# Small attention products in five places of a turn instead of six, and a ring of four for the masked scores

## The chip, the core and the metric

The kernel runs on one core of a Trainium2 chip. The metric is the time of one execution in device microseconds, given as the median of three runs. A core has five engines that run beside each other, each through its own instructions in order: TensorE (PE in the profile, its weight loads PEld), VectorE (DVE), ScalarE (ACT), GpSimd (POOL) and SyncE (SP, which here issues transfers). They wait for each other by semaphores.

## What is computed

A recurrent attention (delta rule), whose output, tokens by 384, goes through a gated dense layer and then through a layer of eight experts of which each token takes one:

```
for t in range(S):                          # 768 steps, 4 x 8 heads of 48
    y[:, :, t] = einsum('bhd,bhde->bhe', q[:, :, t], state)
    v_old = einsum('bhde,bhd->bhe', state, kt)
    state = state + bt * einsum('bhd,bhe->bhde', kt, vt - v_old)
...
h = ((x @ w1) * (x @ w2)) @ w3              # 3072 tokens, 384 -> 1024 -> 1024
x = h @ w_out                               # 1024 -> 384
...
e_idx = argmax(x @ w_gate + modality_bias[modality_id])
out[e_idx == e] = gate_w * (relu(x @ w1[e]) @ w2[e])
```

## The kernel before

**Units, turns and places.** The steps are cut into 24 units: six chunks of 128 steps for each of four batches, all eight heads at once. A unit's steps are handled in two halves of 64. Within a half the recurrence is replaced by the inverse of a 64 x 64 triangular matrix per head, built by doubling; the halves and chunks are joined by the running `state`. TensorE goes through turns u = -1 to 30. Turn u holds some steps of unit u, some of unit u-1 and the preparation of unit u+1. Between these small products (64 x 64 tiles and the like) stand six *dense pieces*, `dense(u, 0)` to `dense(u, 5)`. From turn 6 on a dense piece is a 24th part of the dense layer for one group of 512 tokens (`piece_of`): sixteen pieces `up` of nine products (128x512) and eight pieces `down` of twelve (128x392). The first piece of a group stands at place 2 of turns 6, 10, 14, 18, 22 and 26. In turns 1 to 5 a dense piece is a part of folding `w3` and `w_out` into one matrix (two or three products, `fold`), in turn 0 of `w_gate` and `w_out` (`logit_columns`). The order is written out by hand: each engine has a function `turn(u)` that calls its parts in the order in which they stand, and nothing else moves them.

**A unit's chain.** Keys are scaled (`square` on GpSimd, `sums` on VectorE, `root` on ScalarE, `inverse_lengths` on VectorE, `normalise` on GpSimd), transposed (`key_transposes`, copied by `take_kT`), and multiplied with themselves and with q (`scores`). VectorE masks the scores into `am` (`take_scores`), GpSimd makes the first level of the inverse out of that (`first_level`: nm, inv, nm, inv for the two sides, then am and nm), VectorE transposes it (`turn_first`). Then come `first_pair` and `next_pair` for levels 2 to 5. After each, ScalarE copies the two halves (`take_right`, `take_x`), VectorE masks and transposes the right one (`pick_part`: L940, L947), and that is the next pair's operand. `last_left`, `whole_t`, `whole_x`, `errors` and `final` refine the inverse, with a copy by ScalarE or VectorE after each (`last_part`, `take_whole_t`, `take_whole_x`, `take_error`, `take_T`, which makes `xfin`).

**A step of the state.** Step d = u-1 joins the first half of unit d with the second half of unit d-1: `past_values` (keys times state), `take_rest` on VectorE (adds v into `rest`), `told_values` (xfin times rest), `take_told` on ScalarE (L723 before, into `told`), `questions` (q times state), `answers` (told times am) and `changes` (told times kb), then `take_change` on VectorE (new state) and `take_y` on ScalarE (output), which SyncE sends into `xT` in pieces. When the four units of a group are sent, ScalarE and VectorE split x into two parts (`split_x`: L755, L1014) for the group's dense pieces.

**Dense pieces on the other engines.** After an `up` piece with w=0 ScalarE copies the product (`take_a`: asb, L760), after w=1 VectorE multiplies (`multiply`: asb, L1020), ScalarE copies that as the upper part (`upper_h`: hr, L766), VectorE makes the lower part (`lower_h`: hr, L1025). These calls stand in `dense(u, at)` of the engine concerned, so in its order between the attention's calls.

**Buffers.** `am` has one place for the product of unit u with its own mask and a ring of three (RING) for q times k; `ksq` (squares), `rest` and `told` are buffers of their own. `scores`, `key_transposes`, `past_values`, `questions` and the state's changes share two banks of PSUM (YS), `told_values`, `last_left` and the whole steps two others (BACK).

Stage by stage: turns 0 to 5 with little dense work, turns 6 to 25 with attention and dense pieces, the rest of the dense layer alone until about 583 us, lists and gathers until about 606 us, and the experts.

Of the kernel before, what the change touches and what calls it, by code (L numbers as in the profile page):

```python
# [16 lines left out]
P = 128  # L17
# [14 lines left out]
QRING = 4  # L32
W_SLOTS = 3
# [70 lines left out]
def program(nc, a, out):  # L104
# [19 lines left out]
    with top:  # L124
# [49 lines left out]
        ksq = sbuf(at, "ksq", [P, H, D])  # L174
# [4 lines left out]
        am = sbuf(at, "am", [P, 1 + RING, 2, HH, R])  # L179
# [8 lines left out]
        told = sbuf(at, "told", [P, H, D])  # L188
        state = sbuf(at, "state", [P, B, HH, D])
        kq = sbuf(at, "kq", [P, RING + QRING, 2, HH, R])  # L190
        at.close()
        work.close()
# [342 lines left out]
        def _(pool):  # L535
# [68 lines left out]
            def turn(u):  # L604
                if live(u):
                    first_level(u)
# [4 lines left out]
                if live(u + 1):  # L611
                    beta_keys(u + 1)
# [68 lines left out]
        def _(act):  # L681
# [36 lines left out]
            def take_told(d):  # L718

                act.wait_ge(q["told_done"], d + 1)  # L720
                since(act, q["y_done"], d)
# [97 lines left out]
            def turn(u):  # L819
                if live(u - 1):  # L820
                    take_x(u - 1, 5)
                dense(u, 0)
                if live(u - 1):
                    take_whole_t(u - 1)
                dense(u, 1)
                if live(u):
                    take_right(u, 1)
                if live(u - 1):
                    take_whole_x(u - 1)
                if live(u + 1):  # L830
                    take_kT(u + 1)
                dense(u, 2)
                if live(u):
                    take_right(u, 2)
                    take_x(u, 2)
                dense(u, 3)
                if live(u):
                    take_right(u, 3)
                    take_x(u, 3)
                dense(u, 4)  # L840
                if 0 <= u - 1 <= UNITS:
                    take_told(u - 1)
                if live(u):
                    take_right(u, 4)
                    take_x(u, 4)
# [62 lines left out]
        def _(dve):  # L908
# [16 lines left out]
            def take_scores(u, o):  # L925
# [3 lines left out]
                since(dve, q["y_done"], u - RING + 2)  # L929
                near = 1 + u % RING  # L930
# [19 lines left out]
            def last_part(u):  # L950

                dve.wait_ge(q["left_done"], u + 1)
                nc.vector.tensor_tensor(by_side(corr[:, u % 2, LV % 2]), back_heads, side_plane(R_LAST), ALU.mult
# [23 lines left out]
            def take_rest(d):  # L977
# [3 lines left out]
                since(dve, q["told_done"], d)  # L981
                if len(halves_of_step(d)) == 2:
# [167 lines left out]
            def turn(u):  # L1150
                if live(u):
                    take_scores(u, 0)
                    take_scores(u, 1)
                if live(u - 1):
                    last_part(u - 1)
                dense(u, 0)
                if 0 <= u - 1 <= UNITS:
                    take_rest(u - 1)
                if live(u):
                    turn_first(u)  # L1160
                dense(u, 1)
                if live(u):
# [620 lines left out]
```

## Time and profile before

| | us |
|---|---|
| median of 3 runs | 884.7 (884.5 to 885.63) |
| profiled execution, its own time | 885.81 |
| its span, first to last instruction | 884.1 |
| PE busy | 818.0 (93%) |
| DVE, ACT, POOL busy | 488.7, 341.0, 321.3 |
| chain that ended last | PE 80%, DVE 8%, POOL 4%, issue 3%, ACT 2% |

Times are microseconds from the start of the span. Instructions of one line that follow each other are merged in the timeline: start, length from the first start to the last end, engine, line, operation, what is written and read, how many, and in brackets the engine's idle time before with what ended it. Matmuls are pipelined: one lasts longer than the distance to the next, so places are measured from start to start. The mean granted TensorE clock is 0.973 of full speed.

### The profile page before, as it was taken

What the parts mean: (1) busy time and instruction counts of PE and PEld (TensorE: products, weight loads), DVE (VectorE), ACT (ScalarE), POOL (GpSimd) and SP (SyncE); (2) the same over time, 40 slices, a digit from 0 to 9 for tenths busy, and PEclk for the clock granted to TensorE, in tenths of its full rate; (3) what the DMA queues carried; (4) which work ended last, traced back from release to release, by engine and by line L of the source; (5) the groups of instructions that cost most, each with busy time, mean ns of one, the idle gap of its engine ahead of it and who ended that gap; (6) DMA issues with size and microseconds to landing.
All of it is one profiled execution on the core that took longest, in us unless ns stands there. A gap on an engine that the chain in (4) does not pass through costs nothing.

```text
span 884.1 us, 29661 instructions
## 1 busy us (share of the span) xinstructions
PE 818.0 (93%) x11977; PEld 670.7 (76%) x11978; DVE 488.7 (55%) x882; ACT 341.0 (39%) x630; POOL 321.3 (36%) x373
## 2 busy tenths in 40 slices
PE   4899989999999999999999999954799999999995
PEld 1555657787779777977887798843699899899894
DVE  2778777757775787578667514343653333333331
ACT  1544545545653654464555413204432222121220
POOL 6455544444444445445442008602022221221221
PEclk9999989999999999999999999976799999999998
DMA  8544412111131112122201101029211111111111
GB/s 264 154 126 115 104 29 53 42 42 41 42 90 44 42 44 78 41 46 58 70 19 35 56 14 45 1 70 356 76 47 37 45 43 37 42 36 45 45 37 31
DMA packets 55387, 58.37 MB, mean 66 GB/s; under 512 B 28392, under 2 KB 47608, under 8 KB 54368
## 3 DMA queue, kind: packets, MB, share of 16 engines
q1 hardware_dynamic: 51744, 46.16, 17.9%
q0 software_dynamic: 3520, 10.44, 3.9%
q8 instruction: 93, 1.52, 0.7%
q14 instruction: 30, 0.25, 0.1%
HBM read 42.41 MB, written 9.84 MB: 59 GB/s over the span
## 4 chain that ended last, share of the span: by engine, by line
PE 80%; DVE 8%; POOL 4%; issue 3%; ACT 2%; DMA 1%; SPq 0%; DVEq 0%; POOLq 0%; ACTq 0%
PE banks L1531 22%; PE banks L1680 13%; PE banks L1694 12%; PE banks L1549 10%; PE banks L1494 3%; PE banks L1711 2%; PE banks L1334 2%; PE banks L1380 2%; DVE xr L1014 2%; PE banks L1474 2%; PE banks L1452 2%; POOL nm L580 1%; POOL inv L584 1%; PE banks L1462 1%; PE banks L1441 1%
## 5 line engine op out<-in xcount | busy, mean ns | idle before, releaser
L1531 PE MATMUL banks<-xr,w12r 128*128 128x512 f32 x864 | 223.5, 405 | 1.3 <-DVE xr L1014 1.3
L1531 PEld LDWEIGHTS banks<-xr,w12r 128*128 128x128 f32 x864 | 156.4, 189 | 38.1 <-DVE xr L1014 3.6
L1680 PE MATMUL banks<-experts,kept 128*128 x486 | 124.6, 411 | 8.9 <-DVE experts L1265 8.1
L1680 PEld LDWEIGHTS banks<-experts,kept 128*128 128x128 f32 x486 | 92.8, 196 | 30.2 <-issue 9.6
L1694 PE MATMUL banks<-experts,kept 128*128 x624 | 115.0, 340 | 0.0
L1549 PE MATMUL banks<-kept,hr 128*128 128x392 f32 x576 | 112.1, 346 | 0.0
L1694 PEld LDWEIGHTS banks<-experts,kept 128*128 128x128 f32 x624 | 107.3, 188 | 0.0
L1549 PEld LDWEIGHTS banks<-kept,hr 128*128 128x128 f32 x576 | 100.7, 188 | 2.0
L699 ACT ACTIVATE inv<-banks 128x512 f16<-128x512 f32 x96 | 57.2, 595 | 88.6 <-PE banks L1347 46.3
L568 POOL TENSOR_TENSOR kb<-keys,beta_sb 128x384 f32<-128x384 f32 x24 | 22.7, 945 | 181.1 <-PE banks L1484 181.1
L940 DVE TENSOR_TENSOR picked<-inv,masks_sb 128x512 f16<-128x512 f16 x96 | 50.8, 530 | 58.9 <-ACT inv L699 58.2
L664 POOL DMA_INDIRECT out<-ys,index_now x26 | 26.5, 1020 | 132.3 <-DVE ys L1300 132.3
L705 ACT ACTIVATE inv<-banks 128x512 f16<-128x512 f32 x96 | 57.2, 596 | 37.4 <-PE banks L1383 37.4
L947 DVE STREAM_TRANSPOSE corr<-picked 128x512 f16<-128x512 f16 x96 | 68.3, 711 | 3.4
L894 ACT ACTIVATE kept<-banks 128x512 fp32r<-128x512 f32 x52 | 28.2, 596 | 104.6 <-PE banks L1711 104.6
L1300 DVE TENSOR_SCALAR ys<-banks,xs 128x384 f32<-128x384 f32 x26 | 16.0, 617 | 71.6 <-PE banks L1694 71.6
L1256 DVE TENSOR_SCALAR hid<-banks 128x512 f32<-128x512 f32 x27 | 18.7, 691 | 62.3 <-PE banks L1680 62.3
L877 ACT ACTIVATE hid<-banks 128x512 f32<-128x512 f32 x27 | 16.1, 597 | 90.5 <-PE banks L1680 90.5
L1494 PE MATMUL banks<-wo_x,w3T 128*128 128x392 f32 x128 | 50.1, 517 | 0.0
L1020 DVE TENSOR_TENSOR asb<-asb,banks 128x512 f32<-128x512 f32 x48 | 32.9, 685 | 30.3 <-PE banks L1531 29.9
L1287 DVE TENSOR_TENSOR kept<-banks,kept 128x512 fp32r<-128x512 f32 x52 | 33.5, 685 | 19.3 <-ACT kept L894 19.3
L760 ACT ACTIVATE asb<-banks 128x512 f32<-128x512 f32 x48 | 28.7, 597 | 37.3 <-PE banks L1531 37.3
(163 smaller groups left out, 1263.3 us busy)
## 6 DMA issues: line engine op xcount, KB each, us to landing
raw<-in_moe_w SPq DMA_DIRECT2D x6, 1536.0 KB, 7.6
kq<-in_qT SPq DMA_DIRECT2D x24, 256.0 KB, 2.7
vals<-in_v SPq DMA_DIRECT2D x25, 192.0 KB, 2.8
kept_rows<-rows SPq DMA_DIRECT2D x6, 770.0 KB, 4.8
kraw<-in_k SPq DMA_DIRECT2D x24, 192.0 KB, 2.5
w3T<-in_w3T SPq DMA_DIRECT2D x8, 512.0 KB, 4.4
w<-in_w SPq DMA_DIRECT2D x8, 384.0 KB, 3.7
xT<-yT SPq DMA_DIRECT2D x96, 32.0 KB, 1.9
```

The costliest lines, as they stand in the source:

```text
L699: nc.scalar.activation(inv[:, u % 2, 1].rearrange("p (k g) t -> p k (g t)", k=2), all_pairs(1), ACT.Copy).then_inc(right_taken[level], 1)
L705: nc.scalar.activation(inv[:, u % 2, 0].rearrange("p (k g) t -> p k (g t)", k=2), all_pairs(0), ACT.Copy).then_inc(x_taken[level], 1)
L760: nc.scalar.activation(asb[:, j % 2], psum[:, UP, :], ACT.Copy).then_inc(q["a_taken"], 1)
L940: nc.vector.tensor_tensor(picked[:], inv[:, u % 2, 1], masks[:, level - 1:level, :].to_broadcast([P, H, R]), ALU.mult).then_inc(masked[lev ...
L947: nc.vector.transpose(corr[:, u % 2, level % 2].rearrange("p g t -> p (g t)"), picked[:].rearrange("p g t -> p (g t)")).then_inc(part_read ...
L1020: nc.vector.tensor_tensor(asb[:, j % 2], asb[:, j % 2], psum[:, UP + 1, :], ALU.mult).then_inc(q["h_made"], 1)
L1287: v.tensor_tensor(hTr[:, 1, f * FT // 2:(f + 1) * FT // 2], psum[:, 2 + f, :].rearrange("p (k t) -> p k t", k=FT // 2), hTr[:, 0, f * FT / ...
L1494: last = mm(psum[:, UP + i % 2, 0:WX], w3T[:, i % W_SLOTS, k, :], wo_x[:, k, :], start=(k == 0), stop=(k == FT - 1))
L1531: last = mm(psum[:, UP + w, :], w12r[:, p, w, k, j * P:(j + 1) * P], xr[:, r, k, :], start=(k == 0 and p == r), stop=(k == KT - 1 and p == 1))
L1549: last = mm(psum[:, UP + t % 2, 0:WX], hr[:, p, j, t * P:(t + 1) * P], w34r[:, r, j, :], start=(j == 0 and p == r), stop=(j == FT - 1 and ...
L1680: last = mm(psum[:, f, :], xsr[:, w, p, k, :], experts[:, bass.ds(slot * (2 * WE) + at, FF // 2)], start=(k == 0 and p == r), stop=(k == K ...
L1694: last = mm(psum[:, 4 + w, 0:DM], hTr[:, p, k, :], experts[:, bass.ds(slot * (2 * WE) + at, DM)], start=(k == 0 and p == r), stop=(k == FT ...
```

## The change

The calls in `turn(u)` of the four engines are put in another order. On TensorE:

| before | small products | after | small products |
|---|---|---|---|
| place 0 | last_left, next_pair 5 (u-1) | place 0 | whole_t (u-1), first_pair (u) |
| 1 | past_values, whole_t (u-1) | 1 | past_values, whole_x (u-1), next_pair 2 (u) |
| 2 | key_transposes (u+1), first_pair (u), whole_x (u-1) | 2 | key_transposes (u+1), errors (u-1), next_pair 3 (u) |
| 3 | errors (u-1), next_pair 2 (u) | 3 | scores (u+1), final (u-1), next_pair 4 (u) |
| 4 | final (u-1), next_pair 3 (u) | | dense(u, 3) and dense(u, 4) together |
| 5 | told_values, next_pair 4 (u), questions, answers, changes | 4 | told_values, last_left and next_pair 5 (u), questions, answers, changes |
| end | scores (u+1), joined to the next place 0 | | |

On TensorE, the second turn of a group as it stands before, from the piece before `errors` to `changes`; L1531 is `up`, L1380 `next_pair`, L1428 `final`:

```order
L1531 MATMUL banks<-xr,w12r 128x512 x9
L1417 MATMUL banks<-inv,nm 64x64 x32
L1380 MATMUL banks<-inv,corr 64x2x64 x16
L1531 MATMUL banks<-xr,w12r 128x512 x9
L1428 MATMUL banks<-inv,corr 64x64 x16
L1380 MATMUL banks<-inv,corr 64x2x64 x16
L1531 MATMUL banks<-xr,w12r 128x512 x9
L1452 MATMUL banks<-rest,xfin 64x48 x16
L1380 MATMUL banks<-inv,corr 64x2x64 x16
L1462 MATMUL banks<-kq,state 48x64 x16
L1474 MATMUL banks<-am,told 48x64 x16
L1484 MATMUL banks<-told,kb 48x48 x16
```

The same stretch of the changed kernel, where L1534 is `up`, L1336 `scores`, L1381 `next_pair`, L1362 `last_left` and L1384 `next_pair` of level 5:

```order
L1534 MATMUL banks<-xr,w12r 128x512 x9
L1336 MATMUL banks<-kq 64x128 x16
L1430 MATMUL banks<-inv,corr 64x64 x16
L1381 MATMUL banks<-inv,corr 64x2x64 x16
L1534 MATMUL banks<-xr,w12r 128x512 x18
L1454 MATMUL banks<-rest,xfin 64x48 x16
L1362 MATMUL banks<-corr,inv 64x64 x16
L1384 MATMUL banks<-inv,corr 64x64 x16
L1465 MATMUL banks<-kq,state 48x64 x16
L1477 MATMUL banks<-am,rest 48x64 x16
L1487 MATMUL banks<-rest,kb 48x48 x16
```

Two dense pieces stand together ahead of the told values, and last_left and the pair of level 5 stand among the step's products.

On VectorE, the same turn before, from the lower part and the product of a dense piece (L1025, L1020) over `xfin` to the new state:

```order
L1025 TENSOR_TENSOR hr<-asb,hr 128x512
L1020 TENSOR_TENSOR asb<-asb,banks 128x512
L968 SCALAR_TENSOR_TENSOR xfin<-banks,inv 128x512
L940 TENSOR_TENSOR picked<-inv,masks_sb 128x512
L947 STREAM_TRANSPOSE corr<-picked 128x512
L940 TENSOR_TENSOR picked<-inv,masks_sb 128x512
L947 STREAM_TRANSPOSE corr<-picked 128x512
L1007 TENSOR_TENSOR state<-state,banks 112x384
```

And of the changed kernel, where L931 is `take_scores`, L954 `last_part` and L975 `turn_first`:

```order
L931 TENSOR_TENSOR am<-banks,mb 128x4x2x64 x2
L969 SCALAR_TENSOR_TENSOR xfin<-banks,inv 128x512
L940 TENSOR_TENSOR picked<-inv,masks_sb 128x512
L947 STREAM_TRANSPOSE corr<-picked 128x512
L1027 TENSOR_TENSOR hr<-asb,hr 128x512
L1022 TENSOR_TENSOR asb<-asb,banks 128x512
L954 TENSOR_TENSOR corr<-banks,planes_sb 128x512
L975 STREAM_TRANSPOSE corr<-inv 128x512
L1009 TENSOR_TENSOR state<-state,banks 112x384
```

The masking of the scores, xfin and the mask of level 4 now stand ahead of the lower part and the product of the same dense piece.

On GpSimd, one turn before (kb, keys, then the first level, the squares, the mask):

```order
L568 TENSOR_TENSOR kb<-keys,beta_sb 128x384
L550 TENSOR_TENSOR keys<-kraw,norm 128x8x48
L580 TENSOR_TENSOR nm<-am,planes_sb 128x256
L584 TENSOR_TENSOR inv<-nm,planes_sb 128x256
L580 TENSOR_TENSOR nm<-am,planes_sb 128x256
L584 TENSOR_TENSOR inv<-nm,planes_sb 128x256
L587 TENSOR_TENSOR am<-am,planes_sb 128x512
L591 TENSOR_TENSOR nm<-am,nm 128x512
L542 TENSOR_TENSOR ksq<-kraw 128x384
L559 TENSOR_TENSOR mb<-planes_sb,beta_sb 128x512
```

And in the changed kernel:

```order
L568 TENSOR_TENSOR kb<-keys,beta_sb 128x384
L550 TENSOR_TENSOR keys<-kraw,norm 128x8x48
L542 TENSOR_TENSOR rest<-kraw 128x384
L559 TENSOR_TENSOR mb<-planes_sb,beta_sb 128x512
L580 TENSOR_TENSOR nm<-am,planes_sb 128x256
L584 TENSOR_TENSOR inv<-nm,planes_sb 128x256
L580 TENSOR_TENSOR nm<-am,planes_sb 128x256
L584 TENSOR_TENSOR inv<-nm,planes_sb 128x256
L587 TENSOR_TENSOR am<-am,planes_sb 128x512
L591 TENSOR_TENSOR nm<-am,nm 128x512
```

The first level now follows the squares and the mask, ahead of kb and keys.

The rest of the diff, cut to its core: the ring of `am`, one buffer for `ksq`, `told` and `rest`, and the waits that go with these (`turn` here is GpSimd's; `take_told` is ScalarE's, the next three VectorE's, those from `scores` on TensorE's).

```
+ARING = 4
...
-        am = sbuf(at, "am", [P, 1 + RING, 2, HH, R])
+        am = sbuf(at, "am", [P, 1 + ARING, 2, HH, R])
+        ksq = told = rest
...
             def turn(u):
-                if live(u):
-                    first_level(u)
                 if live(u + 2):
                     square(u + 2)
                 if live(u + 1):
                     beta_mask(u + 1)
-                if live(u + 1):
+                    first_level(u + 1)
                     beta_keys(u + 1)
...
...
             def take_told(d):
+                act.wait_ge(q["left_done"], min(d + 2, UNITS))
...
             def last_part(u):
+                since(dve, q["told_taken"], u)
...
             def take_rest(d):
+                dve.wait_ge(q["summed"], min(d + 4, UNITS))
...
             def take_scores(u, o):
-                since(dve, q["y_done"], u - RING + 2)
+                since(dve, q["y_done"], u - ARING + 2)
...
             def scores(u):
-                since(pe, q["y_taken"], u - 1)
+                since(pe, q["y_taken"], u - 2)
...
             def last_left(u):
-                since(pe, q["place_ready"], ranked_by(u + 1))
...
             def whole_t(u):
+                since(pe, q["place_ready"], ranked_by(u + 1))
...
             def questions(d):
+                pe.wait_ge(q["scores_taken"], 2 * min(d + 3, UNITS))
...
-            def ranks(c):
+            def ranks(c, u):
+                pe.wait_ge(part_ready[LV], min(u + 1, UNITS))
```

## Rows read from the trace of the kernel before

**Rows 1.** Busy time of each engine in two stretches, granted clock, DMA share, GB/s.

```profile
29.00:118.20 89.20, 83.13 (x1855) 52.51 (x1844) 68.93 (x116) 44.33 (x85) 46.66 (x50) 1.00 0.40 112
140.00:181.00 41.00, 40.67 (x854) 31.69 (x853) 29.21 (x50) 20.90 (x40) 19.14 (x20) 1.00 0.18 43
```

**Rows 2.** Timeline of TensorE, a turn beside attention: start, length, engine, line.

```profile
168.80 2.32 PE L1531 MATMUL banks<-xr,w12r 128*128 128x512 f32 x9
171.05 0.45 PE L1417 MATMUL banks<-inv,nm 64*64 64x64 f16 x32
171.33 0.40 PE L1380 MATMUL banks<-inv,corr 64*64 64x128 f16 x16
171.65 2.37 PE L1531 MATMUL banks<-xr,w12r 128*128 128x512 f32 x9
173.95 0.38 PE L1428 MATMUL banks<-inv,corr 64*64 64x64 f16 x12
...
177.31 0.40 PE L1380 MATMUL banks<-inv,corr 64*64 64x128 f16 x16
177.53 0.63 PE L1462 MATMUL banks<-kq,state 48*48 48x64 f32 x32
```

**Rows 3.** Timeline of TensorE, dense pieces alone.

```profile
551.88 14.55 PE L1531 MATMUL banks<-xr,w12r 128*128 128x512 f32 x63
```

**Rows 4.** Timeline of TensorE at the start, turn 0.

```profile
13.01 1.87 PE L1503 MATMUL banks<-woT,wg 128*8 128x512 f32 x2
14.81 1.10 PE L1320 MATMUL banks<-planes_sb,keys 128*112 128x128 f32 x4
17.55 0.64 PE L1347 MATMUL banks<-nm,corr 64*64 64x64 f16 x16 [1.63 <-DVE corr L974]
```

**Rows 5.** Waits from 207 to 459 us: us in total, times, longest.

```profile
PE banks L1380 <- DVE corr L947: 1.8, 3, 0.6
PE banks L1441 <- DVE am L931: 1.1, 3, 0.5
PE banks L1531 <- DVE xr L1014: 0.6, 3, 0.2
```

**Rows 6.** Timeline before a group's start: the piece after changes, copies of x.

```profile
199.85 2.40 PE L1549 MATMUL banks<-kept,hr 128*128 128x392 f32 x12
...
206.32 1.67 ACT L755 ACTIVATE xr<-xT 128x512 fp32r<-128x512 f32 x3
```

**Rows 7.** Timeline from the scores to GpSimd's first level (L580 to L591).

```profile
202.19 1.10 PE L1334 MATMUL banks<-kq 48*64 48x128 f32 x32
...
203.36 1.29 DVE L931 TENSOR_TENSOR am<-banks,mb 128x512 f32<-128x512 f32 x2 [1.25 <-PE banks L1334]
...
206.45 0.69 POOL L584 TENSOR_TENSOR inv<-nm,planes_sb 128x256 f16<-128x256 f16 x1
```

**Rows 8.** Timeline around the told values of one turn.

```profile
320.32 0.71 DVE L947 STREAM_TRANSPOSE corr<-picked 128x512 f16<-128x512 f16 x1
...
323.97 0.68 PE L1452 MATMUL banks<-rest,xfin 64*64 64x48 f32 x32
324.08 0.60 ACT L760 ACTIVATE asb<-banks 128x512 f32<-128x512 f32 x1 [0.64 <-PE banks L1531]
...
324.72 0.49 ACT L723 ACTIVATE told<-banks 128x384 f32<-128x384 f32 x1
...
325.41 0.66 PE L1474 MATMUL banks<-am,told 64*48 64x64 f32 x32
```

**Rows 9.** GpSimd beside a mask; all masks and lower parts, shortest/median/longest ns.

```profile
315.67 1.50 POOL L591 TENSOR_TENSOR nm<-am,nm 128x512 f16<-128x512 f32 x1
...
316.66 0.79 DVE L940 TENSOR_TENSOR picked<-inv,masks_sb 128x512 f16<-128x512 f16 x1
...
L940 DVE TENSOR_TENSOR picked<-inv,masks_sb x48: 406/425/1262, 211.7 to 450.8; 128x512 f16<-128x512 f16 x48
...
L1025 DVE TENSOR_TENSOR hr<-asb,hr x24: 647/728/1133, 222.5 to 436.1; 128x512 fp32r<-128x512 f32 x24
```

More of the change, by code:

```diff
@@ L32 @@
 QRING = 4
+ARING = 4
 W_SLOTS = 3
@@ L191, in program @@
         at.close()
+        ksq = told = rest
         work.close()
@@ L839, in turn @@
                     take_x(u, 3)
+                dense(u, 2)
+                if live(u):
+                    take_right(u, 4)
+                    take_x(u, 4)
+                dense(u, 3)
                 dense(u, 4)
@@ L1151, in turn @@
                 if live(u):
[L1152 to L1155, printed above, removed]
+                    pick_part(u, 1)
                 dense(u, 0)
+                if live(u + 2):
+                    sums(u + 2)
                 if 0 <= u - 1 <= UNITS:
@@ L1159, in turn @@
                 if live(u):
-                    turn_first(u)
+                    pick_part(u, 2)
                 dense(u, 1)
-                if live(u):
-                    pick_part(u, 1)
-                if live(u + 2):
-                    sums(u + 2)
-                dense(u, 2)
                 if live(u - 1):
@@ L1169, in turn @@
                 if live(u):
-                    pick_part(u, 2)
-                dense(u, 3)
+                    pick_part(u, 3)
+                dense(u, 2)
+                if live(u + 1):
+                    take_scores(u + 1, 0)
+                    take_scores(u + 1, 1)
                 if live(u - 1):
@@ L1174, in turn @@
                 if live(u):
-                    pick_part(u, 3)
+                    pick_part(u, 4)
+                dense(u, 3)
                 dense(u, 4)
                 if live(u):
-                    pick_part(u, 4)
+                    last_part(u)
+                if live(u + 1):
+                    turn_first(u + 1)
                 if 0 <= u - 1 <= UNITS:
@@ L1605, in turn @@
                 if live(u):
-                    next_pair(u, 2)
-                dense(u, 3)
+                    next_pair(u, 3)
+                dense(u, 2)
+                if live(u + 1):
+                    scores(u + 1)
                 if live(u - 1):
@@ L1610, in turn @@
                 if live(u):
-                    next_pair(u, 3)
+                    next_pair(u, 4)
+                dense(u, 3)
                 dense(u, 4)
@@ L1615, in turn @@
                 if live(u):
-                    next_pair(u, 4)
+                    last_left(u)
+                    next_pair(u, 5)
                 if step:
```

67 lines of the change are left out of this document (30 added, 37 removed).

## The prediction

> **What bounds the kernel now.** I read the busy time by stretches first, then the TensorE timeline of one turn, then the waits. In the turns where the attention runs beside the dense layers TensorE has something to do nearly always: 40.67 of 41.0 us between 140 and 181 us [rows 1]. So there a change is worth what it takes out of TensorE's own row of work, and costs what it makes TensorE wait. In the early turns (29 to 118 us) TensorE is busy 83.1 of 89.2 us [rows 1]: some 6 us of waits are spread over five turns, and both sides count.
>
> What TensorE loses without waiting is seen between the pieces. A dense piece of nine products takes 2.25 and 2.30 us from its start to the start of the small product behind it (168.80 to 171.05, 171.65 to 173.95) [rows 2]. Where dense pieces follow each other, 63 products take 14.55 us, 2.08 us for nine [rows 3]. So a step from dense to small costs some 0.2 us. The way back costs less: the same 16 products (L1380) take 0.32 us when a dense piece follows (171.33 to 171.65) and 0.22 us when small ones follow (177.31 to 177.53) [rows 2]. Together a place where small products interrupt the dense work costs 0.3 us, whatever stands in it.
>
> **The change, part by part.**
>
> *Five places instead of six.* No product is added or taken away. In turns 1 to 24 one place of six is gone, and dense pieces 3 and 4 follow each other: 24 x 0.3 = 7.2 us gained. The lower bound is the step from dense to small alone, 24 x 0.2 = 4.8; the upper one the dearer of the two dense pieces and the way back, 24 x 0.34 = 8.2.
>
> *Turn 0.* There is little dense work in it, so its waits show. In before, two of the gate's products and the key transposes (13.01 to 15.9) run while the first inverse step waits for its chain from the scores over VectorE and GpSimd; it starts at 17.55 and still waits 1.63 [rows 4]. That chain stays, but now the first step stands directly behind the scores, and those 2.9 us of work come after it. Part of them fills the wait for the second step, which needs a copy, a mask and a transposition (0.6, 0.43 and 0.71 us by their like in rows 8 and 9). I take a loss of 2.4 us; at best 1.2, at worst 4.0, if the second step, which has lost its cover too, is waited for in full.
>
> *Turns 1 to 5.* About 1.2 us are waited per turn. Two things work against each other. The mask and transposition for the second step no longer run beside GpSimd's longest operation, 1.50 us, which today stretches that mask from 0.43 to 0.79 us and more [rows 9]; first_level now runs two dense pieces earlier. But the sum of squares now has to stand ahead of the rest (they share one buffer), with the rest and the second mask behind it, and it waits for GpSimd's square, which waits for the end of the turn before. I count +0.5 us in all; from -2 (0.4 a turn for that chain) to +2.5 (0.5 a turn saved).
>
> *Starts of groups.* At four group starts, the dense work needs x of the group just finished. From the table of waits, three such starts cost TensorE 1.8 us behind the mask (L1380 waiting for L947) and 1.1 us behind the scores' masking (L1441 for L931) [rows 5]: 1.0 us each. Both go: the second step stands before the split of x, and past_values no longer follows the scores of its own turn. In their place: ScalarE's copies of x begin 6.47 us after the changes end (199.85 to 206.32) [rows 6], as the transfers allow; the copy for the third step now stands behind these (ends some 2.1 us later, at +8.6), then mask and transposition (+9.8), and behind these the split of x on VectorE, whose first third (0.65, like the lower half) is ready at about +10.5. TensorE would be ready at +9.7 (changes to there: three dense pieces less one, and three places of 0.6, 1.0 and 1.1 us). So 0.7 us of wait stand where 1.2 stood (the 1.0, and 0.2 for x itself, 0.6 in three [rows 5]): +0.5 us each, 2.0 in all, from 0 to 3.
>
> *The chain to the told values, the place to watch.* In this chain the change costs. Told values are copied by ScalarE, in order behind two copies of the dense layer (hr and asb), and the first of these waits for VectorE's product. In before, VectorE had a place more between. Now VectorE has, from the start of the scores: masking of the scores from +1.17 for 1.29 us [rows 7], xfin (0.65, like one of that pair), mask 0.43, transposition 0.71, lower half 0.65, product 0.65 [rows 8, 9]; then ScalarE's copies of hr and a (0.6 each) and told (0.49) [rows 8]. That is 7.3 us end to end, about 6.9 with the overlap of some 0.08 us that neighbours on one engine show. TensorE needs told for the answers at +1.5 (scores, final, pair), +4.3 (2.08 and 2.25 for two pieces) and +1.44 (323.97 to 325.41 [rows 8]), 7.3 us. Undisturbed it is just in time. But first_level now runs in this stretch: its second inv starts 4.26 us after the scores (202.19 to 206.45) [rows 7], when VectorE's lower half is due (+4.4). The mask beside GpSimd took 0.79 us instead of 0.43; the lower half 1.13 at the longest instead of 0.65 [rows 9]. With the first alone told comes at 7.2, with both at 7.7: a wait of 0 or 0.4 to 0.5 us. It arises only where lower half and hr stand in it: the second and third turn of each of the four groups beside attention, eight turns. (In the first there is no lower half, in the fourth no such copies; turns 23 and 24 have no scores to mask.) I take 0.3 each, 2.4 us in all, since the two starts are within 0.2 us; the bounds are 0 and 4.
>
> The Trainium skill ("SBUF — State Buffer", Who interferes with whom) says that whichever of GpSimd and such a VectorE operation starts first keeps the shared pair of ports for its whole instruction, and the other is blocked fully. The row is milder: the mask at 316.66 ended at 317.45, 0.28 us after GpSimd's operation (315.67 + 1.50) [rows 9], not a whole 0.43. By the page both operations would lose 0.15 us more, 8 x 0.3 = 2.4 us, and the forecast would be 882.2.
>
> Nothing else moves onto the path: the waits added for shared buffers and banks (told after last_left, last_part after told, ranks after last_part) end 0.7 us or more ahead of the products that need them in my walk, save told itself, which last_left delays to where answers are due anyway (+0.88 and 0.49 against 1.44: price 0 to 0.1, in the 0.3). The ring of four lets the scores of turn u+1 be masked before the answers that still read am; without it they would wait until the turn's end. SyncE's loads of q keep some 12 us to land.
>
> **Sum.** 7.2 - 2.4 + 0.5 + 2.0 - 2.4 = 4.9 us. The expert stage behind shifts as a whole. Profiled execution: span 884.1 to 879.2, and its time 885.81 to 880.9. The median of the three timed runs is 884.7, 1.1 under the profiled one: 879.8.
>
> **Rivals.**
> 1. *Both VectorE operations blocked at their longest.* Mask 1.26 instead of 0.43, lower half 1.13 instead of 0.65 [rows 9]: told 1.3 us later than undisturbed, 8.2 against 7.3, 0.9 us in eight turns. The term is 7.4 instead of 2.4: 884.8, no change. For it: first_level is a row of operations without gaps. Against it: the medians, 0.43 and 0.73.
> 2. *The early turns pay (slower).* There a dense piece covers 1.5 us, not 2.25. If the chain square, sums, rest, mask, third step is late, every one of turns 1 to 5 loses 1.5 us more than today, 7.5, and turn 0 its 4.0: 7.2 + 2.0 - 2.4 - 7.5 - 4.0 = -4.7, 889.4. It decides from a loss of 6.8 us in turns 0 to 5 on. Against it: that stretch waits 6 us today, and it would have to double.
> 3. *The pieces side by side gain nothing* (dense piece 4 waits for its bank or its operand, so that it starts no sooner): 0 instead of 7.2, 887.0. Against it: rows 3 holds such neighbours with the same waits.
> 4. *More than forecast*: no wait for told, turn 0 loses 1.2, the early turns gain 2.5: 7.2 - 1.2 + 2.5 + 2.0 = 10.5, 874.2.
>
> **How the numbers follow.** Forecast (876.7 to 882.8) 0.5, rival 1 0.16, rival 2 0.10, rival 3 0.07, rival 4 0.17. About 0.2% (1.8 us) is what a measurement of this kernel can tell from no change. Faster: forecast and rival 4, less 0.03 of the forecast whose bad ends reach no change, 0.64; same: rival 1 and that 0.03, 0.19; slower: rivals 2 and 3, 0.17. The range for eight in ten reaches from rival 4's edge to just short of rival 3: 874.5 to 886.3.
>
> **What would show it.** Right: in a middle turn TensorE's timeline has 18 dense products in a row, about 4.3 us up to the next small one; a turn of the second stage lasts some 20.0 us, not 20.3; L1380's waits for L947 at group starts are gone. Told chain: a wait of the answers for ScalarE's told of up to 0.5 us, in two turns of four; over 0.8 means rival 1. Turn 0: the first fold product starts 1 to 4 us later than 29.0. Wrong: the second group's dense work (209.9 in before) not at least 1 us earlier, which is rival 2, or 18 products that take 4.5 us, rival 3.

## The result, and the profile after

The changed kernel takes 881.32 us (median of six runs, 879.18 to 882.57) beside 885.41 of the kernel before on the same chip: medians 4.1 us apart. The ratio of the comparison, 0.9945 with an interval of 0.9931 to 0.9958, makes some 4.9 us. A second comparison on another occasion gave 0.9975 (0.9961 to 0.9988), 2.2 us. The forecast was 4.9 us. The two results differ by more than their intervals; a part of that lies in the expert stage behind the last dense product, which the change doesn't touch: it took 299.6 us in one trace of the changed kernel and 301.5 in the other, 300.9 in that of before, and between 299.5 and 301.9 in the others shown here. So the traces are compared below up to the last dense product: 583.24 us before, 579.89 and 580.17 after, a gain of 3.35 and 3.07 us, short of the forecast by 1.6 to 1.8 us.

Where it came from is read in two parts. *Up to the told values of step 5* (135.75 us before, 135.50 and 134.79 after) little is won. *From there to the last dense product* it is 447.5 us before, 444.4 and 445.4 after.

The timeline of TensorE answers [rows 2]: both dense pieces now stand together.

```profile
235.75 0.36 PE L1430 MATMUL banks<-inv,corr 64*64 64x64 f16 x12
...
236.33 4.37 PE L1534 MATMUL banks<-xr,w12r 128*128 128x512 f32 x18
240.63 0.68 PE L1454 MATMUL banks<-rest,xfin 64*64 64x48 f32 x32
```

18 products take 4.30 us from their start to that of the told values, where two pieces took 2.25 and 2.30 with a small step between. That is the gain. The waits of TensorE from 132 us to the end of the dense work (us in total, times, longest) show what stood against it. Those of before are [rows 5], which end at 459 us; up to the end of its dense work they add up to 4.4 us, with these two lines in it:

```profile
PE banks L1531 <- DVE xr L1014: 1.0, 4, 0.4
PE banks L1474 <- ACT told L723: 0.5, 2, 0.3
```

The changed kernel:

```profile
PE banks L1487 <- issue: 3.2, 3, 1.2
PE banks L1552 <- issue: 1.2, 1, 1.2
PE banks L1381 <- DVE corr L947: 1.1, 4, 0.3
PE banks L1477 <- ACT rest L722: 0.9, 3, 0.4
PE banks L1534 <- DVE xr L1016: 0.8, 4, 0.2
```

L1380 of before is L1381 here, L1531 is L1534, and the told values now lie in the buffer named rest. The waits for the mask and for x are shorter, those for the masked scores are gone, and the told values are waited for 0.9 us in all (0.5 of it in the last two steps, as before). But the first two lines, 4.4 us, are new: TensorE stands still in the middle of the changes (L1487) or behind them, and nothing that the profile shows is being waited for. Here is one, in the timeline:

```profile
177.67 0.56 PE L1487 MATMUL banks<-rest,kb 64*48 64x48 f32 x29
179.18 0.29 PE L1487 MATMUL banks<-rest,kb 64*48 64x48 f32 x3 [0.95 <-issue]
179.40 0.96 PE L1534 MATMUL banks<-xr,w12r 128*128 128x512 f32 x3
```

In the row of busy times from 140 to 181 us this one stop is seen as well: TensorE was busy 40.67 us there [rows 1], and now is 0.83 less with nearly as many products (854 and 852).

```profile
140.00:181.00 41.00, 39.84 (x852) 31.63 (x851) 28.93 (x50) 21.04 (x40) 19.94 (x21) 1.00 0.18 43
```

At the start, the timeline that answers [rows 4] (a bracket is the idle time ahead of the work, and what ended it):

```profile
17.83 0.63 PE L1349 MATMUL banks<-nm,corr 64*64 64x64 f16 x16 [4.54 <-DVE corr L975]
20.56 0.64 PE L1381 MATMUL banks<-inv,corr 64*64 64x128 f16 x16 [2.10 <-DVE corr L947]
...
33.43 0.93 PE L1497 MATMUL banks<-wo_x,w3T 128*128 128x392 f32 x2
```

The first step waits 4.54 us instead of 1.63, the second 2.10, and the first fold product starts at 33.43 instead of 29.00. From 33 to 132 us the waits are these:

```profile
PE banks L1322 <- DVE rest L985: 3.9, 3, 1.8
PE banks L1322 <- DVE rest L992: 1.3, 1, 1.3
PE banks L1406 <- ACT inv L709: 0.7, 1, 0.7
PE banks L1381 <- DVE corr L947: 0.6, 2, 0.4
PE banks L1497 <- issue: 0.4, 1, 0.4
```

Most of it, 5.2 us, is the key transposes (L1322) waiting for the rest. That stands on VectorE behind the sum of squares (L913), and that waits for GpSimd's square (the second line: how long VectorE sat idle before the sum, and how often):

```profile
L913 DVE TENSOR_REDUCE norm<-rest x1: 553/553/553, 37.5 to 37.5; 128x8 f32<-128x384 f32 x1
...
  POOL rest L542: 1.8, 1
```

### The profile page after: what moved, and what is told of

The parts are those of the page before. It is cut to its first block, busy times and chain, and to the rows that moved or that the text cites. A ratio compares the mean times of both kernels' runs of the same rounds, so it can differ in the third digit from the quotient of the medians.

```text
span 879.5 us, 29715 instructions
## 1 busy us (share of the span) xinstructions
PE 807.0 (92%) x11977; PEld 670.8 (76%) x11978; DVE 476.4 (54%) x882; ACT 340.6 (39%) x630; POOL 323.1 (37%) x373
## 4 chain that ended last, share of the span: by engine, by line
PE 82%; DVE 5%; issue 4%; ACT 3%; POOL 3%; DMA 1%; SPq 0%; DVEq 0%; POOLq 0%; ACTq 0%
PE banks L1534 23%; PE banks L1684 13%; PE banks L1698 12%; PE banks L1552 11%; PE banks L1497 3%; PE banks L1336 3%; PE banks L1715 2%; PE banks L1381 2%; PE banks L1477 2%; PE banks L1454 2%; PE banks L1465 1%; PE banks L1664 1%; PE banks L1487 1%; PE banks L1322 1%; DVE corr L947 1%
## 5 line engine op out<-in xcount | busy, mean ns | idle before, releaser
L1534 PE MATMUL banks<-xr,w12r 128*128 128x512 f32 x864 | 216.7, 401 | 0.8 <-DVE xr L1016 0.8
L1534 PEld LDWEIGHTS banks<-xr,w12r 128*128 128x128 f32 x864 | 157.7, 189 | 36.6 <-issue 1.6
L580 POOL TENSOR_TENSOR nm<-am,planes_sb 128x256 f16<-128x256 f32 x48 | 38.5, 803 | 194.2 <-DVE xfin L969 185.2
L940 DVE TENSOR_TENSOR picked<-inv,masks_sb 128x512 f16<-128x512 f16 x96 | 48.6, 506 | 21.6 <-ACT inv L697 21.1
L765 ACT ACTIVATE hr<-asb 128x512 fp32r<-128x512 f32 x48 | 30.4, 632 | 58.2 <-DVE asb L1022 58.2
L931 DVE TENSOR_TENSOR am<-banks,mb 128x512 f32<-128x512 f32 x48 | 30.9, 686 | 26.1 <-PE banks L1336 25.9
```

Source lines behind the costliest of these rows:

```text
L580: nc.gpsimd.tensor_tensor(nm[:, u % 2, 0, heads], am[:, 0, o], plane64(R_ID, HH), ALU.subtract).then_inc(q["rounded"], 1)
L931: nc.vector.tensor_tensor(am[:, 0:near + 1:near, o].rearrange("p w j t -> p j w t"), psum[:, YS + o, :].rearrange("p (j w t) -> p j w t", ...
L940: nc.vector.tensor_tensor(picked[:], inv[:, u % 2, 1], masks[:, level - 1:level, :].to_broadcast([P, H, R]), ALU.mult).then_inc(masked[lev ...
L1534: last = mm(psum[:, UP + w, :], w12r[:, p, w, k, j * P:(j + 1) * P], xr[:, r, k, :], start=(k == 0 and p == r), stop=(k == KT - 1 and p == 1))
```

## The experiments

**Do the unexplained stops repeat?** The changed kernel once more, unaltered.

> The changed kernel as it is, a second time, for its trace. In its first trace TensorE stands still for 0.4 to 1.2 us at five points inside runs of small products (118.98, 179.18, 222.56, 408.35, 450.50 us), 4.8 us in all, where nothing that the profile shows is waited for; in the kernel before there were two such points, 1.4 us. Theory A, they belong to the program (where its instructions lie when they are fetched): the same products stand still again, 4.8 us within 0.5, and the time is 881.3 within 1. Theory B, they are accidents of one execution: other points or fewer, a sum between 0 and 3 us, and the time differs by as much. The expert stage behind the dense layers, 1.25 us shorter in the first trace than before though no line of it changed, is shorter again by A-like causes, or by 0 within 0.5 if that was an accident.

They repeat at the same products: 0.95, 1.32, 1.21 and 1.87 us, in front of records 6849, 8641, 16577 and 18369 of TensorE's instructions in the trace (products, weight loads and waits counted together), which all leave 193 when divided by 256, as do the stops of before (records 2497, 2753 and 5825). The waits of the second trace, where those of the first are 3.2 and 1.2:

```profile
PE banks L1487 <- issue: 3.5, 3, 1.3
PE banks L1552 <- issue: 1.9, 1, 1.9
```

Theory A holds in place; the sizes vary (5.4 us after 4.4). The time, 883.53, is outside my 881.3 within 1: the expert stage took 1.9 us longer, so its gain in the first trace came from no line of the change.

**Six places again.** One part of the change undone.

```diff
                 final(u - 1)
+                dense(u, 3)
                 if live(u):
                     next_pair(u, 4)
-                dense(u, 3)
                 dense(u, 4)
```

(and likewise on ScalarE and VectorE.)

> One part of the change undone: the fourth inverse step (its two copies and its mask with it) stands again between dense pieces 3 and 4, so that there are six places a turn; all else is as in the changed kernel. My theory (a place costs 0.3 us of TensorE, whatever stands in it): 24 x 0.3 = 7.2 us slower than the changed kernel, 888.5, some 0.3% slower than before, and a middle turn of 20.3 us where the changed kernel has 20.0. Rival (what the two pieces win together is lost again in waits for the told values, since VectorE and ScalarE have a place less there): 3 us or less slower than the changed kernel, about 884.

897.18 us, ratio 1.0143 (1.0126 to 1.0160) to before: some 14 to 15 us slower than the changed kernel, twice what I expected. Most turns are longer by some 0.35 us (0.1 to 0.6), which is near the price that I took. The rest sits in few turns. In one of the two longest, the timeline of TensorE reads:

```profile
317.93 0.39 PE L1406 MATMUL banks<-inv,corr 64*64 64x64 f16 x16 [1.69 <-ACT inv L709]
318.65 0.64 PE L1381 MATMUL banks<-inv,corr 64*64 64x128 f16 x16 [0.33 <-DVE corr L947]
319.22 3.36 PE L1534 MATMUL banks<-xr,w12r 128*128 128x512 f32 x9
```

The fourth mask, one piece later, pushes the routing's row of small VectorE operations behind it, then the state's update, then ScalarE's queue, in which the copy for whole_x stands last. 2.0 us are waited, and then nine products take 3.36 us instead of 2.34: the granted clock of that turn is 0.93 where it is 1.00 in the changed kernel. The other one waits 2.1 us in the same way, at a clock of 1.00. So the early fourth mask is part of the gain in its own right, which the sum didn't have. The split between price and waits is by turns, not by a run of its own.

**The gate's products ahead in turn 0.**

```diff
-            return {1: (0,), 2: (1, 2), 3: (3,), 4: (4, 5)}.get(at, ()) if u == 0 else ()
+            return {(-1, 5): (0, 1), (0, 0): (2,), (0, 1): (3,), (0, 3): (4,), (0, 4): (5,)}.get((u, at), ())
```

> Turn 0 gets a cover back: the six products of the gate stand a place or two earlier, two of them ahead of the first inverse step and one between it and the second, where the changed kernel waits 4.54 and 2.10 us. My theory (turn 0 lost 3.6 us because its work stands behind its waits): the waits there fall by 2.8 us, the third inverse step waits about 1 us more, and the first fold product starts at 31.2 instead of 33.43; the time is 2.0 us shorter than the changed kernel's, 879.3. Rival (GpSimd's chain sets the early turns, from its 8 us row of first_level, products and square): the fold starts earlier but the second group's dense work does not (210.7 within 0.4), and the time gains 0.5 us or less.

882.29 us, ratio 0.9964 (0.9950 to 0.9979); not told apart from the changed kernel. The waits went where I had expected and more came behind them; the first fold starts at 33.41. First the timeline of TensorE, then the row of the stretch 28 to 34 us (length, busy times of TensorE, weight load, VectorE, ScalarE and GpSimd, granted clock, DMA share, GB/s):

```profile
17.84 0.63 PE L1349 MATMUL banks<-nm,corr 64*64 64x64 f16 x16
...
24.32 0.42 PE L1381 MATMUL banks<-inv,corr 64*64 64x128 f16 x16 [1.80 <-DVE corr L947]
...
26.64 0.64 PE L1381 MATMUL banks<-inv,corr 64*64 64x128 f16 x16 [1.03 <-DVE corr L947]
27.21 3.58 PE L1506 MATMUL banks<-woT,wg 128*8 128x512 f32 x4
```

```profile
28.00:34.00 6.00, 5.89 (x77) 3.13 (x76) 2.92 (x7) 2.18 (x5) 5.63 (x7) 0.50 0.87 245
```

The third step came no sooner (24.32, in both), because its mask stands behind the sum of squares; and after these waits the clock was granted at 0.50, the lower level, so that the last four products of the gate took 3.58 us, where four take 1.88 in the kernel with all three edits below.

**The squares in a buffer of their own**, in units 0 to 7, and their sum behind the second mask again.

```diff
+            own = rows[:, 0:1, 0:DM].rearrange("p o (h e) -> p (o h) e", h=H)
+            return own if u < OWN else ksq[:]
...
-                dve.wait_ge(q["summed"], min(d + 4, UNITS))
+                if d + 3 >= OWN:
+                    dve.wait_ge(q["summed"], min(d + 4, UNITS))
```

> In units 0 to 7 the squares go to a buffer that is free until group 0's rows are written, so that the rest no longer waits for the sums of squares, and the sums stand behind the second mask on VectorE again; later units as in the changed kernel. In the changed kernel the key transposes wait for the rest 1.33, 0.40, 1.80 and 1.68 us in turns 1 to 5, 5.2 us. My theory (the shared buffer makes those waits, the chain square, sums, rest): they go, and the time is 3.5 us shorter than the changed kernel's, 877.8, with the second group's dense work near 207.5 instead of 210.67. Rival (the next in line is late as well, the third inverse step or the sum of squares itself by way of the normalised keys): a gain of 1 us or less, with new waits of 4 us in turns 1 to 5.

879.25 us, ratio 0.9941 (0.9920 to 0.9962), 3 us below the changed kernel of the same comparison. The last dense product comes at 578.15 instead of 580.17, the told values of step 0 at 43.8 instead of 46.1. The waits of the key transposes fall from 5.2 to 2.8 us (1.68 of it for unit 8, which still shares, and 1.11 in turn 4, where nothing is shared any more). So the shared buffer, with the place of the sum that goes with it, makes 2.4 us of these waits, and 2.0 of them reach the last dense product. The second group's dense work begins at 208.43, not at 207.5: the wait for unit 8 was missing from my expectation.

**The instructions moved along.** 144 more waits, 72 instructions, ahead of TensorE's first turn; in the changed kernel, in the one before, and with two of the edits above.

```diff
+            for _ in range(145):
                 pe.wait_ge(q["const_in"], 64)
```

> The changed kernel with 144 more waits ahead of TensorE's first turn, on a semaphore that is already there, 72 instructions that do nothing, so that all later ones lie 72 further on. In two traces of the changed kernel TensorE stands still at the same four products, 4.4 and 5.4 us in all; in the trace's records these lie 256 apart or multiples of it (records 6849, 8641, 16577, 18369), and there the last 256 records were used up in 2.2 us, all inside the run told to changes. Theory A (instructions are fetched 256 at a time, and one portion used up in such a run is too short for the next): with 72 more, no boundary lies at the end of such a run in turns 5 to 22; the four stops go, and the time is 4.5 us shorter than the changed kernel's 883, 878.5. Theory B (the stops belong to these products: a bank, a semaphore, the transfers at that time): they stay where they are, time as the changed kernel's within 1.

> The same 72 instructions ahead of TensorE's first turn in the kernel before, whose trace has three such stops (0.95, 0.48 and 0.15 us, 1.6 in all). Theory A: they go, at most one of 0.2 stays, and the time is 1.5 us shorter than before, 884. Between this and the shifted changed kernel the change is then worth what it does apart from the place of its instructions: 5.5 us (3.2 by the first traces up to the end of the dense layers, and 4.4 less 1.6 of stops, less some waits that the time given back meets). Theory B: no change within 1 us, and 3 us between the two.

> The squares in a buffer of their own for units 0 to 10 instead of 0 to 7 (in the earlier run the last wait of the key transposes, 1.65 us in turn 6, was that of unit 8, which shares the buffer again), with the 72 instructions. My theory: that wait goes as well and with it part of the stretch at half clock behind it (124 to 128 us), 2.0 us less than square_apart's 879.25, and the four stops go, 4.5 us: 873. Rival (at group 0's start x and the folds are late in any case, so that the wait only changes its name): 875.

> As the last one, and the gate's products a place or two earlier. In the run with these alone the waits of turn 0 fell by 4.5 us at the first inverse step and 1.2 at the second, but rose by 1.5 and 1.0 at the third and fourth, since the sum of squares held up the third mask, and the clock fell to half at 24 us, so that four of the gate's products took 3.58 us instead of 1.9. My theory: without the sum ahead of it the third step comes 1 us earlier, the clock stays up for longer, and turn 0 ends 1.5 us earlier than with the squares apart alone: 871.5. Rival (the clock falls all the same): no change to the last one within 0.7 us.

All four times missed: ratios 1.0018 (1.0004 to 1.0031), 1.0109 (1.0090 to 1.0128), 0.9980 (0.9968 to 0.9992) and 0.9955 (0.9940 to 0.9969). The edit had a cost that I had overlooked: each of these instructions takes 0.107 us, and they stood behind a semaphore that comes only at 6.35 us, so that the first product slid from 9.4 to 14.4 us. Behind that the traces still answer. In the shifted changed kernel the four stops are gone, and from the told values of step 5 to the last dense product it takes 441.5 us instead of 445.4. It has new ones early (0.98, 1.31 and 0.27 us), again at records that leave 193. In the kernel before, the shift made that stretch longer, 450.2 instead of 447.5, with five small stops of 0.2 to 0.5 us, 1.6 in all where it had 0.15; of the other 1.2, 0.4 are longer waits for the masked scores (1.5 for 1.1), and the rest I have not found. So the place of the instructions matters to before too, and between the two shifted kernels the change is worth 7.7 us (medians 895.23 and 887.52), where I had expected 5.5. The last two differ by the gate's products alone: 1.2 us at the last dense product (581.51 and 580.30).

**The same at no cost**: 24 instructions on a semaphore that is set at 1 us; again alone, with the squares apart (now units 0 to 10), and with the gate's products ahead too.

```diff
+            for _ in range(49):
+                pe.wait_ge(q["key_pad_clear"], 1)
             pe.wait_ge(q["const_in"], 64)
-            pe.wait_ge(q["key_pad_clear"], 1)
```

> The shift again, done so that it costs nothing at the start: 24 instructions that do nothing, on a semaphore that is set at 1 us, not at 6.3 (the 72 of the earlier run took 0.107 us each behind the constants and put the first product from 9.4 to 14.4 us). That run showed the four stops gone and the stretch from the told values of step 5 to the end of the dense layers 441.5 us instead of 445.4. With 24 the boundaries that lay 1 to 12 products off the end of the changes lie 23 to 36 ahead of it, where the shifted run had none that cost; one in turn 4 may stop for 1 us. Theory A: first product at 9.4, the late stops gone, that stretch 441 to 441.5, and the time 3.5 us shorter than the changed kernel's, 0.993 of before. Theory B (what was gained there came from the late start, not from the fetching): the stretch takes 445 again.

> The squares in a buffer of their own for units 0 to 10, with the 24 early instructions. Gains add if the two have nothing to do with each other: the last dense product 2 us ahead of the one with the shift alone, 0.990 of before (877 where before takes 886). If the time given back early is waited for at group 0's start: 0.993 like the shift alone.

> As the last one, and the gate's products a place or two earlier. In the late-started pair that bought 1.2 us (last dense product 580.30 after 581.51). Adding: 0.989 of before. If the clock falls in turn 0 as in the run with the gate's products alone: no better than the last one within 0.7 us.

Alone: 882.67 us, ratio 0.9960 (0.9944 to 0.9976); the stretch takes 442.4 us, three of the four late stops are gone, one stays, where I had expected none:

```profile
PE banks L1487 <- issue: 1.3, 1, 1.3
```

The stop in turn 4 came, with 1.04 us. So a boundary some 24 records ahead of the end of the changes can still cost: the zone is wider than I drew it. Theory A stands, since the early start leaves 442.4, not 445. By its time alone (0.9960 after 0.9975, with intervals that overlap) the gain isn't told from none; the trace shows it.

With the squares apart: 878.95 us, ratio 0.9923 (0.9907 to 0.9938). The last dense product is at 575.15, 5.0 us ahead of the unaltered change and 2.9 ahead of the shift alone: the two gains add. The wait for unit 8 is gone, but at the same place 1.9 us are waited for the inverse steps' operands and for x (L1428, L1390, L1543), so there the rival of the late-started run was right. With all three: 876.27 us, ratio 0.9900 (0.9878 to 0.9922), the fastest here and faster than both kernels. The first fold comes 2.45 us sooner than with two (29.93 and 32.38), but at the last dense product 0.7 is left: the start of group 0 takes the rest back, where the granted clock is lower for longer (0.54 from 120 to 124 us and 0.60 from 124 to 128, with two edits 0.94 and 0.63). In turn 0 the clock did not fall; the row of its stretch:

```profile
28.00:34.00 6.00, 5.59 (x115) 3.76 (x108) 4.84 (x11) 3.05 (x8) 4.86 (x6) 1.00 0.82 249
```

That this comes of the third mask, now ahead of the sum of squares, isn't shown: in the late-started run with the same edits the row from 28 to 34 us has 0.72.

**The chain to the told values, made longer.**

```diff
                 nc.scalar.activation(hr[:, 0, j, :], asb[:, j % 2], ACT.Copy).then_inc(q["h_upper"], 1)
+                nc.scalar.activation(idle[:], planes64[:], ACT.Copy)
```

> A copy of constants that nothing reads, 512 wide, some 0.5 us, stands on ScalarE behind each copy of hr, so between VectorE's product and the copies of asb and of the told values; else the changed kernel. It measures the slack of the chain that my prediction called just in time. In the trace of the changed kernel the copy of asb ends 0.25 us before the told copy may start (241.36 less 0.60 to 240.97 in step 10). If the chain is that tight: 0.3 us of wait for the told values in the 11 turns that have both, 3.3 us slower than the changed kernel. If there is slack of 0.5 us or more (then the term of 2.4 us was wrong by its walk, not by who lost the contention): within 0.7 us of the changed kernel.

883.47 us, ratio 0.9978 (0.9965 to 0.9990); the changed kernel of the earlier comparison had 0.9975. The told copy, which starts 0.96 us behind the told values elsewhere, starts 1.05 us behind in eight turns, and the answers wait:

```profile
PE banks L1479 <- ACT rest L723: 2.0, 10, 0.3
```

2.0 us in ten, where the changed kernel has 0.9 in three; so 0.1 to 0.2 us a turn reach TensorE, and the time shows none of it. Of the 0.5 us put into the chain 0.1 arrives: its slack is some 0.4 us, and it is not just in time. Half of that slack comes with the change: before, the copy started 0.75 us behind the told values, right after that of asb; now it also waits for last_left, until 0.96.

## Why the prediction was right, and where it was not

That the sum came out was luck: the told chain cost 0.4 us instead of 2.4, the stops, which it puts at nothing, took 4.4, and by the traces 1.3 us of the first comparison's gain lie in the expert stage, which no term is about.

*Places, 7.2 us: right.* 18 products take 4.30 us, as written, and rival 3 falls. From the told values of step 5, which stand in turn 6, TensorE goes 110 times from a dense piece to small products in before and 92 times in the changed kernel. These 18 places of the 24 should bring 5.4 us. With its waits and stops taken out the stretch is 443.0 us before, 436.9 and 437.1 in the two traces after, and 437.4 in the run with 72 instructions, where no stop is left: 5.6 to 6.2 us, 0.31 to 0.34 a place.

*Group starts, 2.0: right in part.* Behind mask, masked scores and x, 3.9 us were waited in that stretch of before, and 2.2 are now, the 0.3 for the error's operand among them (L1419): 1.7. But a part of that goes with the stops: with 72 instructions and no stop 3.2 us are waited there, 0.6 to 0.7 less than before. The prediction's sign, that the waits for the mask are gone, did not come: they shrank from 1.8 to 1.1, or to 1.7 without stops.

*Told chain, -2.4: wrong.* TensorE waits 0.9 instead of 0.5 us: of the eight turns priced at 0.3 each, one waits, 0.38. The step that failed is the one on who runs beside whom. I let first_level start behind the masked scores; it also waits until the turn's xfin is done, since it writes the buffer that xfin is made from, and that wait moved along with the call. In the timeline of the one that waits (the other seven have the same lengths to 0.02 us):

```profile
257.59 0.68 DVE L969 SCALAR_TENSOR_TENSOR xfin<-banks,inv 128x512 f32<-128x512 f32 x1
258.19 0.41 DVE L940 TENSOR_TENSOR picked<-inv,masks_sb 128x512 f16<-128x512 f16 x1
258.35 0.86 POOL L580 TENSOR_TENSOR nm<-am,planes_sb 128x256 f16<-128x256 f32 x1 [8.32 <-DVE xfin L969]
...
259.28 0.65 DVE L1027 TENSOR_TENSOR hr<-asb,hr 128x512 fp32r<-128x512 f32 x1
259.29 1.19 POOL L584 TENSOR_TENSOR inv<-nm,planes_sb 128x256 f16<-128x256 f16 x1
...
260.56 0.63 ACT L765 ACTIVATE hr<-asb 128x512 fp32r<-128x512 f32 x1 [2.63 <-DVE asb L1022]
261.14 0.60 ACT L759 ACTIVATE asb<-banks 128x512 f32<-128x512 f32 x1
...
262.27 0.49 ACT L722 ACTIVATE rest<-banks 128x384 f32<-128x384 f32 x1 [0.53 <-PE banks L1362]
```

The mask and the lower half keep their 0.41 and 0.65 us, and GpSimd pays: 1.19 us for what takes 0.68 elsewhere (261.25 in the same trace). The chain is done at 261.74, 0.70 us behind the told values (261.04), here as in the other seven turns. There the told copy starts at 0.96, 0.26 later, and the last run confirms the slack. In this turn it starts at 1.23, so its wait isn't the chain's: it comes at the same instruction of ScalarE in all eleven traces of kernels with the changed order there, and is gone in the last run, which has more copies ahead of it. Its cause stays open. Rival 1 falls. The rule of the Trainium skill ("SBUF — State Buffer", Who interferes with whom), by which the first to start keeps the ports for its whole instruction, names the right loser, if a lead of 0.01 us can be trusted: the lower half started that much ahead. For a full block I estimate 0.68 and 0.64 more, 1.32 us; the row has 0.13 less.

*Stops, 0 in the sum: 4.4 us missing.* They took what the told term had been charged, and more. Of the 5.4 us in the second trace 3.9 came back where the stops were gone (441.5 for 445.4), since the other waits rose from 3.0 to 4.1. The change made its long run of small products longer: told values, last_left, fifth step, questions, answers and changes stand together, 160 products where it was 144. Where a boundary of 256 records falls at the end of that run, TensorE runs out of instructions. In the late turns of before four blocks of 256 were used up in 2.1 us and ended between 13 products ahead of the end of its run and 2 behind it (records 5825, 7617, 13761 and 15553); they cost 0.15 us at most. In the changed kernel four ended between 6 ahead and the end, and cost 0.95 to 1.87 each. That the longer run makes the difference is likely by this, but no run changes its length alone.

*Turn 0, -2.4: too small.* The first fold is 4.4 us later, 0.8 of that for two steps that now stand ahead of it; 3.6 were lost. The failing words are "Part of them fills the wait for the second step": nothing stands between the first step and the second, so all of the 2.10 is waited.

*Turns 1 to 5, +0.5: too small, by as much.* Both mechanisms are there. The key transposes wait 5.2 us for the rest, which is rival 2's chain, where they waited 0.6; but the inverse steps, which waited 3.6 us for their masks between 28 and 132 us of before, wait 0.6.

```profile
PE banks L1380 <- DVE corr L947: 3.6, 6, 1.2
```

By themselves the two lose 1.7 us. What turned that is not in the sum: waits for the masked scores (1.4 us) and for the first inverse step (1.3) went as well, stops fell from 1.4 to 0.4 in the first trace, and the granted clock, 0.50 from 124 to 128 us and 0.80 from 128 to 134 before, was 0.61 and 0.97 in the second trace of the changed kernel, by my estimate from these rows 1.5 us more of full speed. Taken with turn 0 and six places, I had 0.1 us of loss up to step 5 and the traces have 0.25 and 0.96 of gain. My sign for rival 2, the second group's dense work not a microsecond earlier than 209.9, did come (210.67): what was lost by then was made up only later. Rival 2's mechanism was real, and its price was not.

## What to carry to other kernels

Count the places at which small products interrupt dense ones: each costs, here 0.3 us on the average of 18, and joining two dense pieces pays if what was between them finds its operands in time. When a call is moved, write down every wait inside it first, and ask which of them will now end last. A stop in a run of short instructions that repeats at the same instruction and is called "issue" is to be compared with the instruction count, and with the instruction queue's packets in the trace, before it is blamed on anything else.

## What the runs showed of the hardware

TensorE's instruction supply can be the bound. In every trace here the stops up to the end of the dense work that the profile calls issue, of 0.15 to 1.9 us, stand in front of instructions 256 apart or multiples of it, and moving the program by 72 or 24 instructions moves them: four late stops of 5.4 us became none and one, early ones came instead. The page of the changed kernel's profile has the queue that brings them (packets, MB, share): 16.3 KB each.

```profile
q8 instruction: 93, 1.52, 0.7%
```

The trace's DMA records have the times of these packets, and they show what a stop waits for. Ahead of the stop that ended at 179.18 us, shown above, the queue moved one packet between 176.8 and 177.8 us, and none from there to 179.2:

```profile
q8 instruction: 1, 0.02, 5.8%
```

It ran from 176.84 to 177.77, and the product started 1.41 us later. In the 14 traces 1147 such boundaries are crossed up to 582 us, near the end of the dense work, and 57 show a stop of 0.15 us or more. At each of these the next instruction starts 1.2 to 1.6 us after the block's own packet has landed, and at none of the 1147 does it start sooner than 1.2 us after. So the stops are waits for instructions, and belong neither to the products nor to the recording of the trace. A packet takes 0.9 to 1.4 us as a rule. In all four late stops of the first trace it began 0.75 to 0.81 us behind the first instruction of the block before, and that block's 256 were used up in 2.0 us.

The Trainium skill ("Runtime: NRT & Kernel Launch", Instruction fetch mechanics) says that instructions are refilled in blocks of 256, 16 KiB each, and that crossing a block's boundary is mostly hidden. The distance and the size agree with the traces, and "mostly" does too: 1090 of the 1147 crossings show no stop. What the rest cost, 0.95 to 1.87 us at four boundaries of one execution, isn't small. Not every block used up so fast ends in a stop: in the changed kernel three others of 2.0 us, which began earlier in the told values, did not, and their packets began 1.6 to 1.9 us ahead of the block before. What sets a packet's start is open; that the engine could read ahead during the dense piece is my guess.

An instruction on TensorE's queue that only waits on a semaphore already set took 0.107 us, 72 of them 7.7.

GpSimd was the one lengthened in eight turns where it started some 0.01 us second: its operation of 0.68 us took 1.19 beside VectorE's lower half that kept its 0.65.
